# Moving the reciprocal, the weight pieces and the first loads by slots in a three-part attention and feed-forward kernel

## The edit

Six things move. The scores ring has 6 rows for 5, and the ring of stored weights 5 buffers for 6. The reciprocal for a tile comes one slot later, at the head of VectorE's slot, and with it the fp16 halves, the transposes, the product with v and all feed-forward units (first unit slot 5 for 4). Of the first 12 weight pieces VectorE lowers nothing; ScalarE scales half in place, GpSimd the other half, and GpSimd subtracts all. Of the last 16 VectorE lowers a quarter as before, and ScalarE and GpSimd scale three eighths each. At the start SyncE issues v's load early and the second half of w3, the second half of q and k, w1, w_in and w2 in slots 2 to 11, each behind a wait on the search. The products of w3 with the last weight begin in slot 4 for 2 and end in slot 21 for 20; the pieces begin in slot 20 for 18. GpSimd does its piece before the tile's halves.

```diff
-RING = 5
+RING = 6
+W_RING = 5
-FIRST_UNIT_SLOT = 4
+FIRST_UNIT_SLOT = 5
-PRODUCTS_IN_SLOT = {2: 2, 3: 2, 4: 2, 5: 2, 6: 2, 7: 2, 8: 1, 9: 2, 11: 2, 12: 2, 13: 1, 14: 2, 15: 1, 16: 2, 17: 2,
-                    18: 1, 19: 2, 20: 2}
+PRODUCTS_IN_SLOT = {4: 2, 5: 2, 6: 2, 7: 2, 8: 2, 9: 1, 10: 2, 11: 2, 12: 2, 13: 1, 14: 2, 15: 2, 16: 2, 17: 2, 18: 1,
+                    19: 2, 20: 2, 21: 1}
-W_IN_LOADS = {3: 0, 4: 1, 5: 2, 6: 3}
-W2_LOADS = {9: 0, 10: 1}
+W3_LOAD_SLOT, QK_LOAD_SLOT = 2, 3
+W1_LOADS = {4: 0, 5: 1}
+W_IN_LOADS = {6: (0, 1), 7: (2, 3)}
+W2_LOADS = {10: 0, 11: 1}
-SPLIT_SLOTS = {first + i: number + i for first, number, n in ((18, 0, 8), (26, 8, 4), (31, 12, 8), (40, 20, 8))
+SPLIT_SLOTS = {first + i: number + i for first, number, n in ((20, 0, 8), (28, 8, 4), (32, 12, 8), (41, 20, 8))
                for i in range(n)}
...
+            def load_first_weights(slot):
+
+                if slot in (W3_LOAD_SLOT, QK_LOAD_SLOT, *W1_LOADS, *W_IN_LOADS, *W2_LOADS):
+                    sp.wait_ge(search_b, 3 * (slot - 1))
+                if slot == W3_LOAD_SLOT:
+                    load_w3(1)
+                if slot == QK_LOAD_SLOT:
+                    load_q(0, 1)
+                    load_k(0, 1)
+                if slot in W1_LOADS:
+                    half = W1_LOADS[slot]
+                    see_second(0, 2 * half, 2 * half + 2)
+                for k in W_IN_LOADS.get(slot, ()):
+                    load_w_in(k)
...
                 load_q(0, 0)
                 load_k(0, 0)
+                sp.wait_ge(zeros_set, 2)
+                load_v(0)
                 sp.dma_start(wo2[:, :, :], wo2_d.rearrange("(j p) n -> p j n", p=P)).then_inc(w3_loaded[0], 16)
                 load_w3(0)
-                sp.wait_ge(zeros_set, 2)
-                load_v(0)
-                load_w3(1)
-                load_q(0, 1)
-                load_k(0, 1)
-                see_second(0, 0, KD)
...
                 act.activation(piece_place(i, 0), piece_source(i), ACT.Copy, scale=piece_scale(i)).then_inc(piece_high, 1)
+                act.wait_ge(piece_high, i + 1)
+                part = scaled_by_scalar(piece_source(i), i)
+                act.activation(part, part, ACT.Copy, scale=piece_scale(i)).then_inc(piece_scaled[0], 1)
...
             def low_piece(i):
+                if i < STORED:
+                    return
                 dve.wait_ge(piece_high, i + 1)
-                nc.vector.scalar_tensor_tensor(early(piece_place(i, 1), i), early(piece_source(i), i), piece_scale(i),
-                                               early(piece_place(i, 0), i), ALU.mult, ALU.subtract
-                                               ).then_inc(piece_low[i % 2], 1)
+                nc.vector.scalar_tensor_tensor(lowered_by_vector(piece_place(i, 1)), lowered_by_vector(piece_source(i)),
+                                               piece_scale(i), lowered_by_vector(piece_place(i, 0)), ALU.mult,
+                                               ALU.subtract).then_inc(piece_low[i % 2], 1)
...
                 search(new, 0)
+                invert(Tile(slot - 3))
                 search(old, 4)
...
-                invert(Tile(slot - 2))
                 search(new, 2)
...
             def low_piece(i):
 
                 pool.wait_ge(piece_high, i + 1)
-                source = late(piece_source(i), i)
-                pool.tensor_scalar(source, source, piece_scale(i), 1.0, ALU.mult, ALU.mult).then_inc(piece_scaled, 1)
-                pool.wait_ge(piece_scaled, i + 1)
-                pool.tensor_tensor(late(piece_place(i, 1), i), source, late(piece_place(i, 0), i),
-                                   ALU.subtract).then_inc(piece_low[i % 2], 1)
+                part = scaled_by_gpsimd(piece_source(i), i)
+                pool.tensor_scalar(part, part, piece_scale(i), 1.0, ALU.mult, ALU.mult).then_inc(piece_scaled[1], 1)
+                for scaled in piece_scaled:
+                    pool.wait_ge(scaled, i + 1)
+                for low, source, high in zip(lowered_by_gpsimd(piece_place(i, 1), i),
+                                             lowered_by_gpsimd(piece_source(i), i),
+                                             lowered_by_gpsimd(piece_place(i, 0), i)):
+                    pool.tensor_tensor(low, source, high, ALU.subtract).then_inc(piece_low[i % 2], 1)
...
                 set_maximum(Tile(slot - 2))
-                low_probs(Tile(slot - 3))
-                add_eps(Tile(slot - 2))
                 if slot - 1 in SPLIT_SLOTS:
                     low_piece(SPLIT_SLOTS[slot - 1])
+                add_eps(Tile(slot - 2))
+                low_probs(Tile(slot - 3))
```

More of the change, by code:

```diff
@@ L106 @@
 V_SPLIT_SLOTS = (3, 6)
-FIRST_V_SUM_SLOT, FIRST_V_BOUND_SLOT = 3, 5
-FIRST_V_SPLIT_SLOTS = (6, 9)
-MAGNITUDE_SLOTS = {7: 0, 8: 1, 10: 2, 11: 3, 12: 4, 13: 5, 14: 6, 15: 7}
+FIRST_V_SUM_SLOT, FIRST_V_BOUND_SLOT = 2, 4
+FIRST_V_SPLIT_SLOTS = (5, 10)
+MAGNITUDE_SLOTS = {7: 0, 9: 1, 10: 2, 12: 3, 13: 4, 14: 5, 16: 6, 17: 7}
 SUM_PEAKS = [12, 13, 4, 5, 6, 7, 14, 15]
-W_IN_SCALE_SLOT, AB_SCALE_SLOT = 16, 18
+W_IN_SCALE_SLOT, AB_SCALE_SLOT = 17, 20
 W3O_SCALE_SLOT = 25
@@ L116 @@
 W_OUT_SCALE_SLOT = 36
-SPLIT_SLOTS = {first + i: number + i for first, number, n in ((18, 0, 8), (26, 8, 4), (31, 12, 8), (40, 20, 8))
+SPLIT_SLOTS = {first + i: number + i for first, number, n in ((20, 0, 8), (28, 8, 4), (32, 12, 8), (41, 20, 8))
                for i in range(n)}
-FIRST_LOAD_SLOT = 44
+FIRST_LOAD_SLOT = 45
 PIECES = 8
@@ L181, in weighed_in @@
 def weighed_in(slot):
-    t = Tile(slot - 4)
+    t = Tile(slot - 5)
     return t if t.exists() and t.ends_pair() else None
@@ L295, in build @@
     x2s = sb("x2_out", [P, KD, CHUNK], FP32)
-    wr = sb("w_ring", [P, 6, 2, KD, P], FP16)
+    wr = sb("w_ring", [P, W_RING, 2, KD, P], FP16)
     x2p = [sb(f"x2_{part}", [P, KD, CHUNK], FP16) for part in ("high", "low")]
@@ L346, in build @@
     split_more = sb("piece_split_more", [P, 2, 2, 2, KD, P], FP16, at=pinned["w_ring"] + 4 * DM * 2)
-    assert pinned["piece_split_more"] + 2 * 4 * KD * P * 2 <= pinned["x2_high"]
-    assert pinned["w_ring"] + KD * FF2 * 4 <= pinned["piece"]
+    assert pinned["piece_split_more"] + 2 * 4 * KD * P * 2 <= pinned["x2_low"]
+    assert pinned["w_ring"] + KD * FF2 * 4 <= pinned["piece_split"]
     ps = nc.alloc_psum_tensor("scores_ps", [P, 2, 512], FP32)
@@ L368, in build @@
     piece_low = [sem("piece_low0"), sem("piece_low1")]
-    piece_scaled, piece_stored = sem("piece_scaled"), [sem(f"piece_stored{i}") for i in range(4)]
+    piece_scaled, piece_stored = [sem("piece_scaled0"), sem("piece_scaled1")], [sem(f"piece_stored{i}") for i in range(4)]
     ident_set, zeros_set = sem("ident_set"), sem("zeros_set")
@@ L386, in build @@
     x2_high, x2_low = sem("x2_high"), sem("x2_low")
-    w2_loaded = [sem(f"w2_loaded{i}") for i in range(6)]
+    w2_loaded = [sem(f"w2_loaded{i}") for i in range(W_RING)]
     y_copied, y_stored = sem("y_copied"), [sem(f"y_stored{i}") for i in range(KD)]
@@ L439, in piece_source, with lowered_by_vector, scaled_by_scalar, scaled_by_gpsimd @@
         return flat.rearrange("p (u k j) -> p u k j" if which == 5 else "p (k u j) -> p u k j", u=2, k=KD)
[L441 to L451, removed]
+    def lowered_by_vector(a):
+        return a[:, 0:PIECE // 4]
+    def scaled_by_scalar(a, i):
+        return a[:, :, 0:KD // 2, :] if i < STORED else a[:, PIECE // 4:5 * PIECE // 8]
+    def scaled_by_gpsimd(a, i):
+        return a[:, :, KD // 2:KD, :] if i < STORED else a[:, 5 * PIECE // 8:PIECE]
+    def lowered_by_gpsimd(a, i):
+        return [a[:, u, :, :] for u in range(2)] if i < STORED else [a[:, PIECE // 4:PIECE]]
     def pieces_lowered(n):
@@ L534, in see_second @@
                              (w1_d, w2_d)[n][first * P:last * P, :].rearrange("(k p) n -> p k n", p=P)).then_inc(w1_seen, 16)
+            def load_first_weights(slot):
[11 more added lines that the diff above has]
+                    load_w_in(k)
+                if slot in W2_LOADS:
+                    half = W2_LOADS[slot]
+                    see_second(1, 2 * half, 2 * half + 2)
             def load_w_out(part):
@@ L545, in load_piece @@
                 wait(sp, piece_low[i % 2], pieces_lowered(i // 2))
+                if i == 0:
+                    sp.wait_ge(magnitudes_set, 8)
                 dst = stage[:, i % 2, :]
@@ L571, in store_piece, with load_second @@
                                  ).then_inc(piece_stored[i % 4], 16)
-            def load_second(number):
-                spot = number % 6
-                sp.dma_start(wr[:, spot, :, :, :].rearrange("p a k j -> p (a k j)"), wx_d[number, :, :]
+            def load_second(n):
+                spot = n % W_RING
+                sp.dma_start(wr[:, spot, :, :, :].rearrange("p a k j -> p (a k j)"), wx_d[n % SECOND, :, :]
                              ).then_inc(w2_loaded[spot], 16)
             def load_ahead(u):
```

(29 more changed lines are left out.)

## The program it belongs to

```python
# q, k, v: (4, 8, 576, 64) float32; the result is 2304 tokens x 512
scores = scale * np.matmul(q, k.transpose(0, 1, 3, 2))
kth = np.partition(scores, -32, axis=-1)[..., -32:-31]      # 32nd largest of each row
scores = np.where(scores >= kth, scores, -1e9)
attn = np.exp(scores - np.max(scores, axis=-1, keepdims=True))
attn = attn / (np.sum(attn, axis=-1, keepdims=True) + 1e-09)
x = np.matmul(attn, v)                                       # heads side by side: 2304 x 512
h = x @ w_in                                                 # 512 x 2048
x = (h * (1.0 / (1.0 + np.exp(-1.702 * h)))) @ w_out         # 2048 x 512
h = (x @ w1) * (x @ w2) @ w3                                 # w1, w2: 512 x 1024; w3: 1024 x 1024
out = h @ w_out2                                             # 1024 x 512
```

## Baseline

| | |
|---|---|
| median of 3 runs | 1067.9 us (1065.34 to 1068.33) |
| profiled execution, its own time | 1069.15 us |
| its span | 1067.4 us |
| TensorE matmul busy | 952.6 us, 89% |
| VectorE busy | 876.0 us, 82% |
| ScalarE busy | 714.4 us, 67% |
| GpSimd busy | 589.8 us, 55% |
| mean granted TensorE clock | 0.968 |
| TensorE's share of the chain that ended last | 53% |

### Profiler output for the unedited kernel

One profiled execution on the slowest core, in us unless ns is written; L12 is line 12 of the kernel. 1 busy time (PEld: TensorE's weight loads), 2 busy tenths in 40 slices (PEclk: granted clock), 3 DMA queues, 4 the chain that ended last, 5 costly groups with the idle time before them and its releaser, 6 DMA issues.

```text
span 1067.4 us, 21906 instructions
## 1 busy us (share of the span) xinstructions
PE 952.6 (89%) x7672; PEld 650.8 (61%) x7676; DVE 876.0 (82%) x1972; ACT 714.4 (67%) x1462; POOL 589.8 (55%) x826
## 2 busy tenths in 40 slices
PE   4668878787668999999899989999999999999998
PEld 1223345454445666776667767676677667787776
DVE  5688899999989999998999999989999999331020
ACT  3587776796877677777776678768876687442122
POOL 1354377777798555655775556546765566422111
PEclk9888988999889999999999999999999999999999
DMA  9963589977455654785467557763666357623364
GB/s 318 325 176 69 123 232 300 279 180 173 101 159 131 155 125 107 202 183 114 96 145 172 105 107 185 194 132 86 148 146 149 86 116 143 136 77 86 90 176 135
DMA packets 252174, 164.50 MB, mean 154 GB/s; under 512 B 196000, under 2 KB 208288, under 8 KB 251552
## 3 DMA queue, kind: packets, MB, share of 16 engines
q1 hardware_dynamic: 252064, 163.10, 62.5%
HBM read 102.76 MB, written 13.11 MB: 109 GB/s over the span
## 4 chain that ended last, share of the span: by engine, by line
PE 53%; DVE 14%; ACT 10%; issue 9%; POOL 8%; DMA 5%; SPq 1%; POOLq 0%; ACTq 0%; DVEq 0%
PE ff_ps L737 42%; PE x_T_ps L691 4%; PE scores_ps L672 4%; DVE search L1097 2%; DVE top L1094 2%; DVE search L1103 2%; DVE top L1086 2%; DMA w_T<-w_T_in 2%; DMA probs_T<-prob_rows 2%; POOL g_low L1378 1%; ACT prob_rows L890 1%; ACT scores L862 1%; DMA piece<-w 1%; POOL prob_rows L1356 1%; POOL scores L1354 1%
## 5 line engine op out<-in xcount | busy, mean ns | idle before, releaser
L737 PE MATMUL ff_ps<-x_high,w_ring 128*128 128x288 f16 x1024 | 199.0, 286 | 1.5 <-ACT x_out L917 1.1
L1356 POOL TENSOR_TENSOR prob_rows<-scores,prob_rows 128x576 f16<-128x576 f32 x144 | 184.8, 1283 | 12.0
L890 ACT ACTIVATE prob_rows<-scores,inverse_total 128x576 f16<-128x576 f32 x144 | 111.0, 771 | 58.3 <-DVE inverse_total L1114 47.6
L842 ACT ACTIVATE scores<-scores_ps 128x576 f32<-128x576 f32 x144 | 92.4, 642 | 81.0 <-POOL prob_rows L1356 54.5
L737 PE MATMUL ff_ps<-x_low,w_ring 128*128 128x288 f16 x512 | 146.4, 286 | 0.0
L737 PE MATMUL ff_ps<-x_T_high,w_in_high 128*128 128x288 f16 x448 | 131.5, 294 | 15.1 <-DVE gate L1127 10.9
L672 PE MATMUL scores_ps<-keys,queries 64*64 64x288 f32 (+1 forms) x1280 | 107.0, 442 | 38.5 <-ACT scores L842 29.9
L737 PE MATMUL ff_ps<-x_T_low,w_in_high 128*128 128x288 f16 x448 | 131.2, 293 | 0.0
L737 PE MATMUL ff_ps<-x_T_high,w_in_low 128*128 128x288 f16 x448 | 131.2, 293 | 0.0
L737 PE MATMUL ff_ps<-g_high,w_out_high 128*128 128x288 f16 x448 | 128.5, 287 | 0.0
L1378 POOL TENSOR_TENSOR ab_low<-gate,ab_high 128x288 f16<-128x288 f32 x64 | 46.9, 734 | 147.2 <-ACT ab_high L957 147.1
(11 more groups left out here) (120 smaller groups left out, 2176.7 us busy)
## 6 DMA issues: line engine op xcount, KB each, us to landing
w_ring<-second_weights SPq DMA_DIRECT2D x192, 256.0 KB, 3.0
queries<-q_T SPq DMA_DIRECT2D x32, 288.0 KB, 4.4
keys<-k_T SPq DMA_DIRECT2D x8, 576.0 KB, 6.4
out<-y_out SPq DMA_DIRECT2D x32, 144.0 KB, 2.4
w_T<-w_T_in SPq DMA_DIRECT2D x2, 2048.0 KB, 17.2
v_rows<-v_rows_in SPq DMA_DIRECT2D x4, 1024.0 KB, 6.7
w_in_whole<-w_in SPq DMA_DIRECT2D x4, 1024.0 KB, 16.4
piece<-w SPq DMA_DIRECT2D x8, 512.0 KB, 5.4
```

The costliest lines, as they stand in the source:

```text
L737: last = nc.tensor.matmul(out, stationary[i], moving[j], start=first and n == 0, stop=last_one and n == 2)
L842: act.activation(sc[:, t.ring(RING), :].rearrange("p (a b) -> p a b", a=2), ps[:, :, 0:HALF], ACT.Copy).then_inc(s_copied, 1)
L890: act.activation(rows[:, rows_place(t), 0, 0:S], sc[:, t.ring(RING), :], ACT.Copy, scale=rinv[:, r:r + 1]).then_inc(prob_high, 1)
L1356: pool.tensor_tensor(rows[:, rows_place(t), 1, 0:S], row, rows[:, rows_place(t), 0, 0:S], ALU.subtract).then_inc(prob_low, 1)
```

## Measured

Change in run time: +3.0%.

The changed kernel takes 1099.0 us (median of 4 runs, 1096.87 to 1102.02) against 1068.1 us for the kernel before, timed beside it. The ratio is 1.030, 95% interval 1.0264 to 1.0336: slower by 3%, where 1051 us was forecast. The ratio is taken over fast runs alone, and leaves out one execution of the kernel before that took 2840.1 us.

A forecast was written before the change was run, and what follows sets the result against it. VectorE's list and waits were taken to pace the front, TensorE the time from about 345 us. Gains of 26 and 2 less 8 us made 20, shaded to 17: 1051 us, range 1038 to 1065.

The forecast's parts named there:

- the stretch after about 345 us bound by TensorE: From about 345 us to the end, TensorE sets the time, busy 398 of 415 us in the steady stretch.
- an earlier gate: Steady stretch: TensorE idles 17 of 415 us; a later reciprocal lets gates come earlier, worth perhaps 2 us.
- The rival named for the other side: Front held by ScalarE and GpSimd; freed waits move, the slot of delay stays: about 1074 us; chance of slower 0.10.
- The front: Before about 345 us, VectorE's list and waits pace the slots; savings there together about 26 us.
- the later products and pieces: Products and pieces start two slots later, which may cost 2 us more.
- The reciprocal's 20.1 us of waits: Front: 16 waits before the reciprocal should nearly vanish with a slot of slack; 10 us counted.
- the 7.6 us behind the weight loads: Front: one wait before a reciprocal, transposes queued behind weight loads; loads by slot should remove about 7 us.
- The pieces, counted for 7 and 2: Twelve lowerings leave VectorE, 13 us, 7 counted; GpSimd scales half as much in the last 16, 7 us, 2 counted.
- the 0.45 of the sum: Last 16 pieces: GpSimd scales half as much, about 0.45 us less each.
- The slot of delay at the end: Every feed-forward unit starts one slot later, paid at the end as TensorE is full: about 6.3 us.
- Five buffers for the stored weights: Five buffers for the stored weights should be enough; no cost counted.

## Looking back

### Why the prediction was wrong

The main cause of the measured 1099 us: the change moved ScalarE's high half of a tile one slot later and left GpSimd's low half of the same tile where it was. Before, GpSimd took up in a slot what ScalarE had finished in the slot ahead. After, GpSimd waits for the same slot's high half, and behind that low half in GpSimd's list stands the maximum that ScalarE's next exponential needs. That closes a loop over both engines in every slot: exponential, copy, high half, scaling, low half, low halves of the blocks, maximum, next exponential. ScalarE waited for the maximum 140.5 us between 350 and 850 us, where the kernel before has 6.3. With VectorE computing the maximum and nothing else changed, the kernel took 1049.8 us and the wait was 7.1 us; the same edit in the kernel before, which has no such loop, made it slower, 1077.1 us. With ScalarE's copy of new scores taken out of the loop, everything else as changed, it took 1072.5 us. With the loads and the pieces as before and only the later slot, the two rings and GpSimd's order left of the change, it took 1106.7 us.

Point by point:

- The forecast had the stretch after about 345 us bound by TensorE in both kernels, with 2 us to gain from an earlier gate. This is the step that failed. From tile 48 to tile 143 the time went from 571.8 to 611.6 us, 40 us more, and TensorE's busy time from 500 to 915 us from 398 to 382. In the kernel before, ScalarE and GpSimd could run ahead in slots with little work and fall back in slots with much: from one exponential to the next it took 5.7 us with no block for GpSimd to lower and 5.6 with four. The loop took that freedom: the same distances became 4.8 and 8.8 us, and a long slot could no longer borrow from a short one. The forecast weighed each engine's total and not the distance in slots between producer and consumer, which for the pair of halves went from one to none.
- The rival named for the other side, that ScalarE and GpSimd hold the front because their piece work grows, so that the freed waits move instead of going, gave about 1074 us. For the waits it was nearly right: up to the start of tile 48 VectorE's waits, without the first, were 27.9 us before and 26.4 after, since 12.7 us of new waits for ScalarE took the place of what was saved ahead of the reciprocal (13.7 us for 27.7). But that was not the loss: it lay in the steady stretch, and came with the old pieces too.
- The front was forecast to gain about 24 us (26 less 2 for the later products and pieces). It gained 17.0 at tile 48, and 27.4 with the maximum on VectorE (308.6 us against 336.0). With the loop cut at the other place (GpSimd's low half a slot later and first in its slot) it gained 13.5 (322.5 us). So it is open whether the loop alone kept the front from the 24.
- Its terms were off. The reciprocal's 20.1 us of waits, counted for 10, and the 7.6 us behind the weight loads, counted for 7, became 13.7 us in the changed kernel, but nearly as much came back as waits for ScalarE, so these 17 us were not gained there; what the front did gain was VectorE's work, busy 279.8 us up to the start of tile 48 for 295.6. The pieces, counted for 7 and 2, gave nothing in a kernel without the loop: with the maximum on VectorE, new pieces took 1049.8 and old ones 1046.3 us, within each other's intervals. The new pieces took 16.6 us of work off VectorE in the first 345 us and gave ScalarE 18.5 us more. GpSimd's scaling went from 909 ns for 768 columns to 584 ns for 384, which is 0.33 us less and not the 0.45 of the sum, and ScalarE took 615 ns for its share of the same pieces.
- The slot of delay at the end was forecast at 6.3 us and measured 6.7 (last tile's start to the end, 159.6 and 166.3 us).
- Five buffers for the stored weights were forecast to be enough, and are: alone in the kernel before they gave a ratio of 1.000.

The Trainium skill says in "Trainium Architecture — The Big Picture", "What this means for kernel authors", that the engines run in parallel unless a semaphore stands between them. The trace agrees, and shows what the sentence leaves to the reader: two waits that face each other inside one slot made ScalarE and GpSimd, 65% and 53% busy over the span, take turns (140.5 us of waits one way and 125.8 the other, from 350 to 850 us).

What stays open: without the later slot, the loads gained 11 us by tile 24 and gave all of it back by tile 48 (335.7 us against 336.0), with it they kept their gain (with the maximum on VectorE and the old pieces, 1060.0 us without the loads by slot and 1046.3 with them, 0.9% as ratios; 0.7% in the changed kernel). That the slot of slack keeps it is measured; which wait gives it back otherwise was not isolated. Part of it may be work put off, as the versions without the later slot start the products and the pieces later than the kernel before. Nor is it known what holds the kernel with the low half a slot later and first in GpSimd's slot (1065.1 us) some 16 us above the one with the maximum on VectorE; in the two profiled executions 13.9 us of the difference lie ahead of tile 48 and 6.9 between tile 48 and tile 143.

### What to carry to other kernels

When one stage of a software pipeline is moved by a slot, list for every pair of producer and consumer the slots between them, before and after, and then follow each engine's list behind the consumer: a pair that comes down to the same slot is a wait in every slot, and if anything behind it feeds the producer's next slot, it is a loop whose length is a lower limit on the slot, whatever the engines' busy shares say. Its length is the sum of the instructions from one to the next, here 5.66 us in a slot with one block to lower. In a profile its signs are that all engines are less busy in the same stretch, that two of them name each other as releaser in nearly every slot, and that a slot's length follows its own work where it did not before. The cheap ways out are to hand the small operation that closes the loop to a third engine (here 49 us for 0.20 us of VectorE a tile, though the same edit cost 9 us where there was no loop), or to move work that needn't be in it behind it (here 27 us for two lines); and moving one more instruction by a slot can close another loop: with GpSimd's low half a slot later too, but behind an addition that needs the same slot's exponential, the kernel took 1283.4 us, and 1065.1 with that low half ahead of the addition.

### What the runs showed of the hardware

- A DMA transpose issued from SyncE at 35.67 us, with five loads issued before it not yet landed, held the sync queue for 10.0 us; the same transpose, issued at 35.28 us with one load not yet landed, held it for 1.5 us.
- GpSimd took 745 ns for a scaling of 576 columns, with one input, and 1284 ns for a subtraction with two, a ratio of 1.7. The Trainium skill, "GPSIMD Engine Reference", "4.1 Engine selection", says that GpSimd is about 2x slower than VectorE where an elementwise operation has two inputs, and roughly at line rate where it has one. The rows agree that the second input costs on this engine; no run here shows the comparison with VectorE.
- The slots repeat closely every 36, which is two chunks, loop or no loop: 46 of 49 distances between exponentials in the kernel after, and 51 of 55 in the kernel before, came back within 0.03 us (in the kernel before 3.82, 5.25, 7.01 and 3.82, 5.25, 7.02 us). Such repetition is no sign of a closed chain; what sets the two apart is that the distances follow the work of the slot.
